# Reordering the work at the seam between head pairs in an attention and mixture-of-experts kernel

### Which function is being tuned?

```python
# q, k, v: (2, 8, 768, 64); proj: (64, 6)
scale = 1.0 / np.sqrt(D)
q_bits = (np.einsum('bhsd,dk->bhsk', q, proj) > 0)
k_bits = (np.einsum('bhsd,dk->bhsk', k, proj) > 0)
...
mask = q_bucket[:, :, :, None] == k_bucket[:, :, None, :]
scores = np.where(mask, scale * np.matmul(q, k.transpose(0, 1, 3, 2)), -1e9)
scores = scores - np.max(scores, axis=-1, keepdims=True)
attn = np.exp(scores)
attn = attn / (np.sum(attn, axis=-1, keepdims=True) + 1e-09)
x = np.matmul(attn, v)
# then h = x @ w_in, y = (h * sigmoid(h)) @ w_out, then the experts
```

### Which lines change?

Seven places of the attention change. Two of four left-over M products and MT go from steps 0 and 1 to step 2. Step 0's low part goes from GpSimd to VectorE and step 1's from VectorE to GpSimd. ScalarE copies the sums of the pair before between step 1's two exponentials instead of after them. The high part of q is subtracted on GpSimd in step 0 before the low part of that step's place in its list. The sync queue fetches the sums ahead of most features, and lays the second head's shift after them. The inverses go to DRAM in one transfer instead of two, are made a step sooner, and xf and xt stand at steps 8 to 10 in all pairs.

```diff
-LEFT_ITEMS = [_M[20:23], _M[23:24] + _MT[1:2]]
+LEFT_ITEMS = [_M[20:22], [], _M[22:24] + _MT[1:2]]
-LEFT_PLACES = [(1, 4, 7), (0, 6)]
+LEFT_PLACES = [(2, 7), (), (4, 4, 9)]
-LOW_AT = (2, 3), (1, 2)
+LOW_AT = (2, 3), (0, 2)
-LOW_ON_DVE = (4, 5, 8, 9), (1, 2, 3, 4), (1, 3, 5, 7, 8, 9, 10, 11)
+XF_AT, XT_AT = (8, 9), (9, 10)
+LOW_ON_DVE = (4, 5, 8, 9), (0, 2, 3, 4), (1, 3, 5, 7, 8, 9, 10, 11)
...
-            def spread_parts(p, u, a):
-                sp.wait_ge(lo_ready, NX * p + NX)
-                parts_to(sp, u, a)
+            def spread_parts(p, u, a, which=range(5)):
+                if which[-1] < 3:
+                    sp.wait_ge(hi_ready, NX * p + NX)
+                else:
+                    sp.wait_ge(lo_ready, NX * p + NX)
+                parts_to(sp, u, a, which)
...
             def store_inverse(p):
                 sp.wait_ge(inverse_ready, p + 1)
-                for a in (0, 1):
-                    sp.dma_start(inverse_rows[a:a + 1, :].rearrange("o (p c) -> (o p) c", p=P), inverse[:, a, :]).then_inc(inverse_out, 16)
+                sp.dma_start(inverse_rows.rearrange("a (p c) -> p a c", p=P), inverse[:]).then_inc(inverse_out, 16)
...
                 spread_feature(p + 1, 1 - u, 0, "q")
-                lay_shift(p, u, 1)
+                if not first:
+                    gather_sums(p - 1)
+                sp.wait_ge(work_free, NI * p + at(p, "M", 1, KT - 1, 1) + 1)
                 spread_feature(p + 1, 1 - u, 1, "q")
                 for a in (0, 1):
                     spread_feature(p + 1, 1 - u, a, "k")
-                if not first:
-                    gather_sums(p - 1)
-                spread_parts(p + 1, 1 - u, 0)
+                lay_shift(p, u, 1)
+                spread_parts(p + 1, 1 - u, 0, range(3))
                 if not first:
                     store_inverse(p - 1)
+                spread_parts(p + 1, 1 - u, 0, range(3, 5))
+                if not first:
+                    spread_inverse(p - 1)
                 spread_query_masks(p + 1, 1 - u)
                 spread_key_masks(p + 1, 1 - u)
-                if not first:
-                    spread_inverse(p - 1)
                 spread_parts(p + 1, 1 - u, 1)
...
-            def exponentials(p, s, kind):
+            def exponentials(p, s, kind, read=None):
                 act.wait_ge(scores_full, STEPS * p + s + 1)
                 act.wait_ge(probs_used, STEPS * p + s + 1)
                 act.activation(probs_hi[s % RING][:, :, 0:HALF], score_ps[s % 2][:, :, 0:HALF], ACT.Exp, scale=float(D) ** -0.5)
+                if read:
+                    read_sums(*read)
...
-                    exponentials(p, s, kind)
-                    if s == LAG - 1 and not first:
-                        read_sums(p - 1, 1 - u, 1)
+                    exponentials(p, s, kind, (p - 1, 1 - u, 1) if s == LAG - 1 and not first else None)
...
# VectorE
-                    of_x = s - (STEPS - 5 if last else STEPS - 3)
-                    if of_x in (0, 1) and not first:
-                        normalise(p - 1, 1 - u, of_x)
+                    if s in XF_AT and not first:
+                        normalise(p - 1, 1 - u, XF_AT.index(s))
...
-                    if s == LAG + 1 and not first:
+                    if s == LAG and not first:
                         invert(p - 1)
...
# GpSimd
-                    if first and s in LOW_AT[kind]:
+                    if not last and s in LOW_AT[kind]:
                         split_low(p + 1, "qk"[LOW_AT[kind].index(s)])
                     if s in LOW_ON_POOL[kind]:
                         low_exponentials(p, s, kind)
-                    if kind == STEADY and s in LOW_AT[kind]:
-                        split_low(p + 1, "qk"[LOW_AT[kind].index(s)])
...
-                    if s >= STEPS - 2 and not first:
-                        split_x(hp_before, p - 1, 1 - u, s - STEPS + 2)
+                    if s in XT_AT and not first:
+                        split_x(hp_before, p - 1, 1 - u, XT_AT.index(s))
```

More of the change, by code:

```diff
@@ L87 @@
 LEFT = int(_ENDS[-1])
-LEFT_TODO = [range(LEFT, LEFT + len(LEFT_ITEMS[0])), range(LEFT + len(LEFT_ITEMS[0]), NI)]
+_LEFT_ENDS = LEFT + np.cumsum([0] + [len(x) for x in LEFT_ITEMS])
+LEFT_TODO = [range(int(a), int(b)) for a, b in zip(_LEFT_ENDS[:-1], _LEFT_ENDS[1:])]
 FIRST_ITEMS = _J + _M[:2 * KT] + _MT[0:1] + _M[2 * KT:] + _MT[1:2]
@@ L463, in store_inverse @@
                 sp.wait_ge(inverse_ready, p + 1)
-                for a in (0, 1):
-                    sp.dma_start(inverse_rows[a:a + 1, :].rearrange("o (p c) -> (o p) c", p=P), inverse[:, a, :]).then_inc(inverse_out, 16)
+                sp.dma_start(inverse_rows.rearrange("a (p c) -> p a c", p=P), inverse[:]).then_inc(inverse_out, 16)
             def spread_inverse(p):
-                sp.wait_ge(inverse_out, 32 * p + 32)
+                sp.wait_ge(inverse_out, 16 * p + 16)
                 for a in (0, 1):
@@ L1200, in pair @@
                         split_values(p + 1, 1 - u)
-                    of_x = s - (STEPS - 4 if last else STEPS - 2)
-                    if of_x in (0, 1) and not first:
-                        split_x(hp_before, p - 1, 1 - u, of_x)
+                    if s in XT_AT and not first:
+                        split_x(hp_before, p - 1, 1 - u, XT_AT.index(s))
                     if s in (LAG + 1, LAG + 2) and last:
@@ L1459, in invert @@
                 if not (isinstance(p, int) and p == 0):
-                    dve.wait_ge(inverse_out, 32 * p)
+                    dve.wait_ge(inverse_out, 16 * p)
                 dve.reciprocal(inverse[:], sums[:]).then_inc(inverse_ready, 1)
```

### What did one profiled run look like?

One profiled execution on the slowest core, in us unless ns is written; L12 is line 12 of the kernel. 1 busy time (PEld: TensorE's weight loads), 2 busy tenths in 40 slices (PEclk: granted clock), 3 DMA queues, 4 the chain that ended last, 5 costly groups with the idle time before them and its releaser, 6 DMA issues.

```text
span 634.7 us, 10689 instructions
## 1 busy us (share of the span) xinstructions
PE 617.3 (97%) x3205; PEld 543.4 (86%) x3205; DVE 411.5 (65%) x733; ACT 393.8 (62%) x604; POOL 357.5 (56%) x271
## 2 busy tenths in 40 slices
PE   8899999999999999999999999999999999999996
PEld 6789989999999998888888888888878888898885
DVE  5787878787787855342336776327777457877682
ACT  3667777787878688544346664446656463767761
POOL 5837778796969675465555445554445814332321
PEclk9999999999999999999999999999999989999999
DMA  7676656565665723444455656574444657999810
GB/s 199 166 157 156 175 130 173 119 177 124 172 157 152 159 51 92 125 148 145 141 163 172 212 168 226 166 232 133 149 132 125 242 174 233 405 398 402 292 42 26
DMA packets 75291, 111.17 MB, mean 175 GB/s; under 512 B 12017, under 2 KB 38987, under 8 KB 75260
## 3 DMA queue, kind: packets, MB, share of 16 engines
q1 hardware_dynamic: 73138, 107.10, 56.6%
q0 software_dynamic: 1600, 3.10, 1.3%
q10 hardware_dynamic: 522, 0.59, 0.3%
HBM read 76.58 MB, written 13.45 MB: 142 GB/s over the span
## 4 chain that ended last, share of the span: by engine, by line
PE 55%; issue 22%; POOL 15%; DVE 3%; ACT 3%; DMA 1%; POOLq 1%; SPq 0%; ACTq 0%; DVEq 0%
PE value_ps L787 13%; POOL wo_lo L1866 7%; PE bank L1039 6%; PE work_ps L736 5%; PE bank L865 5%; POOL wi_lo L1862 5%; PE score_ps L762 4%; PE score_ps L769 4%; PE bank L1079 3%; PE bank L1050 3%; POOL probs_lo L1816 2%; PE bank L1025 1%; PE bank L875 1%; PE bank L877 1%; PE bank L876 1%
## 5 line engine op out<-in xcount | busy, mean ns | idle before, releaser
L1816 POOL TENSOR_TENSOR probs_lo<-probs,probs_hi 128x772 fp32r<-128x772 f32 x60 | 115.3, 1922 | 50.4 <-ACT probs L1164 50.2
L1424 DVE TENSOR_REDUCE half_max<-work_ps 128x1 f32<-128x384 f32 x180 | 97.7, 554 | 21.6 <-PE work_ps L736 16.8
L1157 ACT ACTIVATE probs_hi<-score_ps 128x768 fp32r<-128x768 f32 x96 | 78.2, 814 | 51.7 <-PE score_ps L769 51.3
L1866 POOL TENSOR_TENSOR wo_lo<-raw_rows,wo_hi 128x512 fp32r<-128x512 f32 x48 | 63.0, 1312 | 83.4 <-ACT wo_hi L1233 83.3
L1528 DVE TENSOR_TENSOR gf<-bank,sig 128x512 f32<-128x512 f32 x48 | 33.2, 691 | 96.9 <-ACT sig L1247 96.7
L1247 ACT ACTIVATE sig<-bank 128x512 f32<-128x512 f32 x48 | 28.7, 598 | 102.1 <-PE bank L865 102.0
L1862 POOL TENSOR_TENSOR wi_lo<-raw_rows,wi_hi 128x512 fp32r<-128x512 f32 x48 | 71.2, 1484 | 32.6 <-ACT wi_hi L1187 31.0
L787 PE MATMUL value_ps<-probs_hi,v_hi 128*128 128x386 f32 x192 | 66.5, 346 | 5.9 <-ACT den L1176 3.1
L736 PE MATMUL work_ps<-k_mask,q_mask 76*128 76x384 f32 x184 | 64.2, 352 | 1.8 <-DVE half_max L1424 1.6
L787 PE MATMUL value_ps<-probs_hi,v_lo 128*128 128x386 f32 x192 | 65.7, 342 | 0.0
L787 PE MATMUL value_ps<-probs_lo,v_hi 128*128 128x386 f32 x192 | 65.7, 342 | 0.0
(11 more groups left out here) (241 smaller groups left out, 1438.7 us busy)
## 6 DMA issues: line engine op xcount, KB each, us to landing
w_raw<-in_moe_w SPq DMA_DIRECT2D x8, 2048.0 KB, 12.9
raw_rows<-in_moe_w_in SPq DMA_DIRECT2D x48, 256.0 KB, 3.0
raw_rows<-in_moe_w_out SPq DMA_DIRECT2D x48, 256.0 KB, 2.7
w_raw<-in_moe_w SPq DMA_DIRECT2D x16, 512.0 KB, 4.0
w_more<-in_moe_w SPq DMA_DIRECT2D x4, 2048.0 KB, 13.7
q_hh<-hi_rows SPq DMA_DIRECT2D x32, 192.0 KB, 3.6
expert_rows<-pad_rows SPq DMA_DIRECT2D x19, 257.0 KB, 4.7
raw_q<-in_q SPq DMA_DIRECT2D x8, 384.0 KB, 3.3
```

Of the source, the lines that this page charges most:

```text
L1157: act.activation(probs_hi[s % RING][:, :, 0:HALF], score_ps[s % 2][:, :, 0:HALF], ACT.Exp, scale=float(D) ** -0.5)
L1424: dve.tensor_reduce(half_max[a][:, x, h:h + 1], ps, AX.X, ALU.max).then_inc(work_free, 1)
L1816: pool.tensor_tensor(probs_lo[s % RING][:], full[:], probs_hi[s % RING][:].bitcast(F32), ALU.subtract).then_inc(probs_pool, 1)
L1866: pool.tensor_tensor(wo_lo[:, s, :], raw_out[:, s, :], wo_hi[:, s, :].bitcast(F32), ALU.subtract).then_inc(wo_ready, 1)
```

### How fast was the old version?

| | |
|---|---|
| median of three runs | 635.15 us (635.08 to 636.65) |
| the profiled execution: its time | 636.66 us |
| its span in the trace | 634.7 us |
| granted TensorE clock, share of full speed | 0.997 |
| TensorE busy | 617.3 us (97%) |
| VectorE busy | 411.5 us (65%) |
| ScalarE busy | 393.8 us (62%) |
| GpSimd busy | 357.5 us (56%) |
| attention, 30 to 275 us: TensorE busy | 237.97 of 245 us |
| seam of 82.0 to 94.3 us: TensorE busy | 11.21 of 12.30 us |
| seam of 111.7 to 124.0 us: TensorE busy | 11.53 of 12.30 us |
| between them, 94.3 to 111.7 us: TensorE busy | 17.40 of 17.40 us |

### What was expected?

TensorE was taken as nearly always busy, losing time at the seams between head pairs. Gains of 2.5 + 1.4 = 3.9 us, of which 3.6 were kept, gave 631.5 us, range 629.4 to 634.6.

### Faster or slower?

Slower: a run takes 2.0% more time than it did.

The changed kernel takes 648.94 us (median of 4 runs, 648.22 to 649.54) against 635.9 us for the kernel before beside it: a ratio of 1.0199, 95% interval 1.0171 to 1.0227. It is 13.0 us slower; some 3.6 us faster was forecast. The profiled execution of the changed kernel has a span of 646.9 us, against 634.7 us before.

The account below looks back on a forecast made before the run.

Parts of the forecast that it names:

- lie off the path: Attention: the earlier xf and xt, and one transfer fewer for the inverses, were given no share in the gain.
- one seam's gain: Seam between two head pairs: 0.36 us gained at each, counted over seven seams as 2.5 us.
- the 0.77 us wait at the first value product: Seam shown: TensorE's wait before the new pair's first value product should vanish, though not all of it would last.
- 0.36 us a seam: Lasting gain at each seam, from two maxima products at 0.18 us each; 2.5 us over seven seams.
- the two products that left the stretch: Two maxima products leave the stretch before step 1's scores, saving 0.18 us each.
- the transpose as the danger: Step 2: transpose holds TensorE some 0.45 us; with 0.3 us lost net per seam, about 637.3 us; slower had chance 0.06.
- a stall of up to 1.4 us at the reciprocal: One early seam: VectorE stalls up to 1.4 us for the sums' transfer; most should go, counted as 1.4 us.

### Why was the prediction wrong?

**The main cause: xf a step sooner collides with GpSimd.** The forecast said that the earlier xf and xt "lie off the path". That step failed, and it is the main cause of the 13.0 us. Nothing waits for xf's result there, but VectorE works its list in order, and the next maxima, for which TensorE waits, stand behind it. At step 8, xf, which reads two SBUF operands, comes 0.16 us after GpSimd has started a low part of 1.84 us; it is held until that one has ended and takes 2.10 us instead of 0.61, and TensorE then waits 1.25 us. That happens in all six steady pairs: they went from 29.24 to 30.47 us. With xf and xt put back there, xf took 0.61 us again, a steady pair 28.96 us and the kernel 640.25 us, 8.0 us of the 13.0 recovered (9.1 us in the steady pairs, part of it lost again to a lower granted clock at that kernel's start, down to 0.50 where the changed kernel has 1.00). With the kernel before left as it was and only xf and xt moved a step sooner, the kernel took 645.66 us, 10.4 us more than without. With xf kept in step 8 but moved to the end of GpSimd's operation and the gap behind it, it took 0.63 us, and TensorE's wait for maxima fell from 8.0 to 0.8 us; the step was not too full, the moment was wrong. (That kernel still took 645.36 us: its steady pairs were 5.2 us shorter in all, but its TensorE ran at a granted clock down to 0.50 between 20 and 28 us, and its first pair ended 3.5 us later.)

**The second cause: the last pair is not a seam like the others.** The forecast multiplied one seam's gain by seven, the last pair's among them, and did not look at that pair's own order. There the sync queue has another list: the shift's transfer, which carries the transposed maxima and so needs the transpose, stands ahead of two weight loads and of the sums. With the transpose in step 2 all of these were late: VectorE stood 4.86 us at the reciprocal, TensorE 2.63 us behind it, and then TensorE's granted clock was 0.57 of full over 3.6 us. Full is its level of 2.4 GHz; from 247.3 us on it was 0.50, the lower level of 1.2 GHz, with matmuls 0.32 us apart instead of 0.18. From mark to mark the pair grew from 24.54 to 30.71 us; some 0.9 us of that is work that moved behind the mark. With xf and xt put back it took 30.51 us; fetching the sums ahead of the shift as well brought it to 28.08 us and the kernel from 5.0 to 1.7 us over the kernel before; putting the weight loads ahead of the shift too, to 26.60 us and the kernel to 0.55 us over (ratio 1.0012, 0.9999 to 1.0025). What is left of the pair's 6.2 us is the moved work and 1.16 us more idle time of TensorE, 0.85 us of it at the transpose.

**In the seam the wait went as forecast, and the gain was smaller.** The forecast had the 0.77 us wait at the first value product vanish, and 0.36 us a seam remain as gain. The wait did vanish; with xf back, steady pairs took 28.96 us against 29.24, a gain of 0.28 us a pair, 1.7 us over six. That the gain comes from the two products that left the stretch, as the forecast reasoned, no run shows by itself. The forecast named the transpose as the danger, at 0.45 us; TensorE waited 0.34 us for it in each steady pair, and 1.66 us in the last pair (0.85 with xf and xt put back), where the maxima stand behind another low part.

**A row was misread.** The forecast put a stall of up to 1.4 us at the reciprocal into "one early seam" and counted 1.4 us as gain. The two waits behind that row are 0.47 us in an early seam and 1.35 us after the last pair's end, at 257.67 us, where the change does nothing: it is 1.34 us there after the change. At most 0.47 us was to be had.

With xf and xt put back in the steady pairs, and the sums and the weight loads ahead of the shift in the last one, what was left of the change came out within the measurement of the kernel before: the steady pairs gained 1.7 us, the start 0.8 us, and the last pair lost 2.1 us, 0.9 us of it work that moved there from the start.

### What carries over to other kernels?

An operation whose result nobody is waiting for is still on the path if it shares an in-order list with one that somebody is; its length depends on what the neighbouring engine has just begun, so look at what GpSimd does at the new place before moving a VectorE operation that reads two operands from SBUF. A change to a steady loop should be read a second time in the peeled last pass, along every queue's list: one late item holds all behind it. And a wait given as "total, times, longest" has to be looked up in the timeline before it is placed.

### What did the runs show of the hardware?

- xf (128x384, two SBUF inputs) took 0.61 us where it started ahead of a GpSimd subtraction (128x772, two SBUF inputs), and that one, 0.12 us behind it, took 2.20 us instead of 1.86. Behind such a subtraction xf ended 0.41 or 0.42 us after that one's end, whether it had started 0.16, 0.49, 1.03, 1.40 or 1.63 us after it: 2.10, 1.77, 1.22, 0.85 and 0.63 us long. The reductions, which read PSUM, kept their 0.56 us beside the same GpSimd operations.
- After TensorE had been busy 0.08 us of 2.70, the granted clock over the next 3.6 us was 0.57 of full (2.4 GHz), and 0.50, the lower level of 1.2 GHz, from 1.0 us on, with matmuls starting 0.32 us apart, not 0.18. The stall of 2.63 us so cost some 1.5 us more (3.6 x 0.43, an estimate from these numbers).
- The same kernel start ran at the full clock in one profile (the changed kernel's) and at 0.50 from 22 to 26 us in another, with the first pair ending at 52.77 and 56.26 us: a difference of 3.5 us that the change under test had no part in.
